# A head's weighted values issued in five pieces instead of three, in an attention stage followed by two feed-forward stages

**Trace summary.** How to read it: one execution, slowest core, us unless ns; L and a number is a source line. 1 busy time by engine, 2 the same in 40 slices (tenths; PEclk the granted TensorE clock), 3 DMA queues, 4 the chain that set the end, 5 groups by cost and what they waited for, 6 DMA issues and landing times.

```text
span 955.1 us, 13447 instructions
## 1 busy us (share of the span) xinstructions
PE 892.1 (93%) x4966; PEld 778.9 (82%) x4966; DVE 393.9 (41%) x758; ACT 412.0 (43%) x695; POOL 320.4 (34%) x214
## 2 busy tenths in 40 slices
PE   2699999999999889999999999998899999999998
PEld 2566666676665689999999999998789998989986
DVE  4477676767774732122221222212233333333322
ACT  1576676676675323343443434421443323223222
POOL 1222020000060035676646566479564110100100
PEclk8699999999999979999999999999799999999999
DMA  7346525623432014666565544444343010000000
GB/s 157 98 124 171 122 79 142 169 69 84 116 111 86 26 41 142 200 200 222 173 198 190 179 160 155 138 155 130 119 157 89 33 44 22 33 0 0 34 1 33
DMA packets 69747, 105.13 MB, mean 110 GB/s; under 512 B 33364, under 2 KB 35412, under 8 KB 69684
## 3 DMA queue, kind: packets, MB, share of 16 engines
q1 hardware_dynamic: 56240, 74.32, 27.0%
q0 software_dynamic: 5488, 15.51, 5.1%
q10 hardware_dynamic: 7956, 14.49, 4.5%
HBM read 64.61 MB, written 20.81 MB: 89 GB/s over the span
## 4 chain that ended last, share of the span: by engine, by line
PE 84%; DVE 6%; issue 3%; ACT 2%; SPq 2%; DMA 1%; POOL 1%; ACTq 0%; DVEq 0%; POOLq 0%
PE psS L864 15%; PE psS L1003 14%; PE psS L1018 9%; PE psS L882 7%; PE psV L746 7%; PE psT L732 5%; PE psS L721 5%; PE psV L1018 5%; PE psV L882 4%; PE psM L882 4%; DVE W L1074 2%; PE psM L708 2%; PE psT L897 1%; ACT probT L1395 1%; PE psM L703 1%
## 5 line engine op out<-in xcount | busy, mean ns | idle before, releaser
L527 POOL TENSOR_TENSOR W<-staged,W 128x1024 fp32r<-128x1024 f32 x80 | 191.4, 2394 | 133.1 <-ACT W L1455 115.3
L864 PE MATMUL psS<-xT_hi,W 128*128 128x416 f32 x512 | 142.2, 359 | 1.1 <-DVE xT_lo L1270 1.1
L1003 PE MATMUL psS<-x2T_hi,W 128*128 (+1 forms) x512 | 134.5, 344 | 3.9 <-issue 3.9
L1386 ACT ACTIVATE prob<-psS,exp_arg 128x768 f32<-128x768 f32 x96 | 95.5, 994 | 37.1 <-DVE exp_arg L1083 37.0
L1080 DVE TENSOR_REDUCE neg_max<-psS 128x1 f32<-128x768 f32 x96 | 91.5, 953 | 45.9 <-PE psS L721 45.0
L721 PE MATMUL psS<-W 128*128 128x384 f32 x384 | 94.4, 369 | 11.7 <-DMA W<-k_hi 10.0
L1395 ACT ACTIVATE probT<-psT 128x768 f32<-128x768 f32 x96 | 78.0, 812 | 59.0 <-PE psT L732 57.4
L1003 PEld LDWEIGHTS psS<-x2T_hi,W 128*128 128x128 f32 x512 | 94.7, 191 | 9.4 <-issue 4.2
L1276 DVE SCALAR_TENSOR_TENSOR hT_lo<-psS,hT_hi 128x416 fp32r<-128x416 f32 x64 | 37.9, 592 | 155.9 <-ACT hT_hi L1448 155.9
L721 PEld LDWEIGHTS psS<-W 128*128 128x128 f32 x384 | 65.5, 196 | 38.9 <-issue 34.8
L864 PEld LDWEIGHTS psS<-xT_hi,W 128*128 128x128 f32 x512 | 92.8, 188 | 2.3 <-issue 1.2
(11 more groups left out here) (258 smaller groups left out, 1410.1 us busy)
## 6 DMA issues: line engine op xcount, KB each, us to landing
staged<-in_moe_w SPq DMA_DIRECT2D x64, 512.0 KB, 3.6
ys_dram<-x_sb ACTq DMA_DIRECT2D x68, 208.0 KB
W<-q_hi SPq DMA_DIRECT2D x32, 192.0 KB, 3.3
W<-k_hi SPq DMA_DIRECT2D x32, 192.0 KB, 3.7
staged<-in_moe_w_in SPq DMA_DIRECT2D x8, 512.0 KB, 3.4
staged<-in_moe_w_out SPq DMA_DIRECT2D x8, 512.0 KB, 3.6
q_raw<-in_q SPq DMA_DIRECT2D x16, 192.0 KB, 4.0
k_raw<-in_k SPq DMA_DIRECT2D x16, 192.0 KB, 3.7
```

The lines of the kernel that those rows point to most:

```text
L527: nc.gpsimd.tensor_tensor(W[:, at + BLOCK:at + BLOCK + CH], staged[:, n % 2], W[:, at:at + CH].bitcast(F32), ALU.subtract).then_inc(s_spli ...
L864: mm = nc.tensor.matmul(psS[:, 0, f % 2, 0:TM], W[:, at:at + P], x[:, t % 2, c], start=c == 0 and n == 0, stop=c == DC - 1 and n == 2)
L1003: mm = nc.tensor.matmul(psS[:, 0, f % 2, 0:GN], W[:, at:at + P], x[:, bass.ds(buf + c * GN, GN)], start=c == 0 and n == 0, stop=c == DC - ...
L1386: nc.scalar.activation(prob[:, o, :].rearrange("p (a c) -> p a c", a=2), psS[:, o, :, 0:HALF], ACT.Exp, bias=exp_arg[:, o, 0:1], scale=exp ...
```

**Starting point.**

| what | value |
|---|---|
| time, median of 3 | 957.33 us |
| the profiled execution's own time | 957.01 us |
| its span, first to last instruction | 955.1 us |
| mean granted TensorE clock | 0.974 |
| first attention step's transposes, last step's | 28.15 us, 295.44 us from the start |
| line 746 in the attention stage | 360 records on psV, 68.0 us busy |

**Computes.**

```python
q_bucket, k_bucket = hash bits of q @ proj and k @ proj, as one number per token
scores = scale * q @ k.T, where the buckets are equal, else -1e9
attn = softmax(scores)                     # per head 768 x 768
out = attn @ v                             # the "weighted values", 768 x 64 per head
x = moe(out reshaped to 1536 x 512)        # 8 experts, 512 -> 1024 -> 512
return (gelu_like(x @ w_in)) @ w_out       # 512 -> 2048 -> 512
```

**Change tried.** The number of parts becomes NT - 1 = 5. Part 0 to part 3 hold one chunk each and part 4 holds chunks 4 and 5. They are issued in each of the steps t = 1 to 5 of the next head, at the same place of the step. Every wait on s_AV counts CHUNKS, and so counts five a head. The matmuls, their order among themselves, their operands and their accumulation flags stay; nothing is changed on another engine.

```diff
-    CHUNKS = NT // 2
+    CHUNKS = NT - 1
...
-                for c in (2 * part, 2 * part + 1):
+                for c in range(part, part + 1 if part < CHUNKS - 1 else NT):
...
-                if t % 2 and hd:
-                    weighted(hd - 1, t // 2)
+                if t and hd:
+                    weighted(hd - 1, t - 1)
```

**Outcome.** About level: a run takes 0.3% less time than it did.

The changed kernel takes 954.14 us, the median of 5 runs (953.03 to 955.29), against 957.33 for the kernel before: a ratio of 0.997, 95% interval 0.9959 to 0.9982. It is faster by 3 us, and the forecast was 954.5. Its profiled execution has a span of 952.2 us, 2.9 less than before.

What follows compares the result with a forecast made beforehand. Heavy attention steps were bound by TensorE, light ones by psT's round trip. Paying 10.8 us of switching to regain 13.6 of waits gave -0.4 - 1.6 - 0.3 - 0.5 = -2.8 us: 954.5 us, range 951.3 to 959.5.

Steps and rivals of the forecast that it cites:

- The price of a part's ends: Attention stage: each added part costs TensorE 0.36 us for both ends, 10.8 us over 30; a one-chunk part takes 0.80.
- Rival 1: The ends of a short part cost more, 0.14 us each, losing overlap with neighbours: +5.6, 963 us; chance 0.15.
- The waits that pay it: Steps t = 1 to 5 of the heads: 13.6 us of waiting on psT and on units come back.
- The sign "no 1.81": TensorE's timeline after: no step of 1.81 us from head 1 on, but at t = 3 of head 15.
- Rival 2: Waits come back elsewhere: units at t = 3 and 5, or psT's round trip; +0.8, 957 to 958 us; chance 0.25.
- The wait for W stays: Odd heads, t = 0 and 1: units still wait 0.5 and 0.7 us for VectorE's W, ahead of the part in order.
- Rival 3: More comes back: odd heads' wait at t = 1 or 0 shortens, seven pairs at 0.5, 3.5 us, 951 us; chance 0.08.
- Even heads -0.4, odd -1.6: Steps t = 1 to 5: six even heads with units 0.06 us less each, seven odd heads 0.23 less each.
- a sign of being wrong: Steps t = 2 to 4: a new wait on the scale factors or on exponentials would make the prediction wrong.
- Head 14 -0.3: Head 14, without units: 12.71 us before by head 11's steps, 12.44 after, -0.3 us.
- the other engines have room: Other engines get no instruction; their step is under 1.81 us where TensorE doesn't hold them, new shortest full step 2.36.
- Step 0 keeps its length: Step 0 of each head has no part and was taken to keep its length.

**Why the prediction was right.**

- *The price of a part's ends.* Right. In the changed kernel a one-chunk part leads on in 0.796 us in 56 of the 60 cases, the 0.80 taken from first and last pass of a two-chunk part. A step of 2.35 us less the prediction's own 1.38 for transposes and scores leaves 0.97, of which two passes of 0.32 leave 0.33 for the ends (0.36 forecast). The forecast took 0.36 from a step of 3.03 us, whose transposes had waited and were drawn 0.03 longer. What the same ends cost elsewhere, 0.30, suggests that the figure belongs to the neighbours and not to the part. Rival 1 didn't happen.
- *The waits that pay it.* Right, and shown by taking half of the copy away: light steps before were psT's round trip, and after the change no step t = 1 to 5 of heads 1 to 14 is. The sign "no 1.81" was put too broadly: besides t = 3 of head 15, step 0 of heads 14 and 15, which has no part, still takes 1.81. Rival 2 is out by the wait lines (5.6 to 0.4 us) and by t = 5's unit.
- *The wait for W stays.* Right, 8.4 us and 8.4, and right for the reason given: with the part ahead of the unit it goes. Rival 3 didn't happen by itself, but the order made it.
- *Even heads -0.4, odd -1.6.* Measured -0.8 and -1.9. An even head gave 0.10 to 0.17 us where 0.06 was expected, from starts read to hundredths of one head. Odd heads gave 0.25 to 0.30 where 0.23 was expected, but 1 and 13, which had taken 14.01 and 14.29 before, gave 0.4 each, and head 5 gave 0.03. There line 1083 is held for 1.62 us by GpSimd's line 522, and the scores of t = 3 wait for the exponentials: the very wait that the prediction named as a sign of being wrong, in one head of thirteen.
- *Head 14 -0.3.* Wrong: 0.0 with its step 0. The prediction said that the other engines have room, and counted busy time. Room in the mean doesn't help where one short instruction of VectorE is held for 1.9 us by GpSimd's. The 12.71 us before were not read from head 14 either but taken over from head 11. It took 12.88, and 2.46 in step 0, so that the holds cost it 0.8 us before and 1.1 after. The step's own sum, 12.44, was right as soon as GpSimd was away.
- *Step 0 keeps its length.* Wrong for head 2: +0.6 us, where a unit waits for GpSimd's scaling of q, whose time is set by weight loads and not by TensorE's pace. A shorter stage in front only waited longer. This and head 14 used up the surplus of the even and odd heads, and head 0 added 0.2 us by chance, so that the total of 2.8 us was hit by luck better than its terms deserve.

The Trainium skill, "SBUF — State Buffer", section "SBUF: two separate sides", says that a VectorE instruction in a mode that uses two ports, or one with two SBUF inputs against a GpSimd instruction that reads SBUF, excludes GpSimd's: whichever starts first has the port for its whole length. The trace agrees: 0.16 us alone, 1.88 beside line 522, and 0.14 to 0.21 with one input of one column. It would also cover the six-column line of 1.83 us, if that runs in such a mode, which no run here shows.

**What to carry to other kernels.**

Cutting a block of work in pieces costs at the ends of every new piece (0.33 us for both here) and pays only in a step whose wait is longer than that; so work out each step's own work and its floor, and add up the differences step by step. Before splitting work to fill a wait, look at what stands behind the waiting instruction: here putting it in front was worth 4.6 us, more than the split's 3, and took away what the split had given the odd heads. Before counting on an engine that has room in the mean, look for its short instructions that take many times their usual length: here the trace of the kernel before had them. Two gains that fill the same idle time don't add up.

**What the runs showed of the hardware.**

A VectorE instruction over 128 x 2 elements with two SBUF inputs took up to 1.88 us instead of 0.16 while GpSimd's 128 x 1024 instruction ran, and ended with it; replacing it by two with one input and one column each removed the hold there: heads 3, 5 and 14 became 3.1 us shorter together, the kernel 2.2 us faster by the ratios (0.9922 to 0.9899). A `tensor_scalar` with one input of six columns was held too, 1.83 us. A further group of matmuls with 64-column weights, put among such with 128 columns, cost 0.33 us over its passes of 0.32 between transposes and scores, 0.30 between scores and transposes, and nothing between two parts in a row. The groups differ in more than the columns (operands, PSUM bank), and no run separates these.
